# Scoring the first two query tiles of a head pair in one visit of TensorE

## What was changed

Tile 0 and tile 1 of a pair are scored in one visit, at the place where tile 0 was scored. A bank holds tile 0 in columns 0 to 127 and tile 1 in columns 128 to 383. One product of the identity with a mask of 384 columns per head (triangle, zeros, triangle) starts the bank, and the scores are added onto it. VectorE reads tile 0 after both tiles are there. The wide mask is built on GpSimd by three more instructions at the start. Steps with t = 1 are not scored on their own any more.

```diff
--- before.py
+++ after.py
@@ -44,6 +44,7 @@
 QN = [128, 128, 128, 128, 64]
 W = [q + n for q, n in zip(Q0, QN)]
 LAST = NT - 1
+AT = [0, P, 0, 0, 0]
 PAIRS = BH // 2
 STEPS = PAIRS * NT
 UNITS = 2 * NT - 1
@@ -121,6 +122,7 @@
         ident_b = sb("ident_b", [P, P], BF16, att)
         mask_b = sb("mask_b", [P, P], BF16, att)
         mask4_b = sb("mask4_b", [P, D], BF16, att)
+        mask2_b = sb("mask2_b", [P, 3 * P], BF16, att)
         lg = sb("lg", [P, TILES, E], F32, att)
         slot_i = sb("slot_i", [P, CAP], I32, att)
         slot_f = sb("slot_f", [P, CAP], F32, att)
@@ -406,7 +408,10 @@
                                  pattern=[[-1, P]], channel_multiplier=1))
             step(g.tensor_copy(ident_b[:], ident[:]))
             step(g.tensor_copy(mask4_b[0:64, :], mask_b[0:64, 0:64]))
-            g.tensor_copy(mask4_b[64:128, :], mask_b[64:128, 64:128]).then_inc(masks, 1)
+            step(g.tensor_copy(mask4_b[64:128, :], mask_b[64:128, 64:128]))
+            step(g.memset(mask2_b[:, P:2 * P], 0.0))
+            step(g.tensor_copy(mask2_b[:, 0:P], mask_b[:]))
+            g.tensor_copy(mask2_b[:, 2 * P:3 * P], mask_b[:]).then_inc(masks, 1)
             pool.wait_ge(masks, 1)
 
             for r in range(2):
@@ -521,7 +526,17 @@
                 if n >= 1:
                     pe.wait_ge(maxed, units_to(n - 1))
                 qs = slice(Q0[t], Q0[t] + P)
-                if t < LAST:
+                if t == 0:
+                    for hd in range(2):
+                        mm(bank(hd, 3 * P), ident_b[:], mask2_b[:], start=True, stop=False)
+                    for tt in range(2):
+                        for hd in range(2):
+                            r = slice(64 * hd, 64 * hd + 64)
+                            last = mm(bank(hd, W[tt], AT[tt]), q_t[r, p % 2, Q0[tt]:Q0[tt] + P], k_t[r, p % 2, 0:W[tt]],
+                                      start=False, stop=(tt == 1))
+                        if tt == 0:
+                            last.then_inc(scores, 1)
+                elif t < LAST:
                     for hd in range(2):
                         r = slice(64 * hd, 64 * hd + 64)
                         mm(bank(hd, W[t]), q_t[r, p % 2, qs], k_t[r, p % 2, 0:W[t]], start=True, stop=False)
@@ -600,7 +615,6 @@
             transposed(0, 0)
             transposed(0, 1)
             score(0)
-            score(1)
             pe.wait_ge(c0_a, 1)
             pe.wait_ge(c0_v, 1)
             spread_sums(256, S).then_inc(c0_ps, 1)
@@ -645,7 +659,7 @@
                     pe.wait_ge(pt_v, LAST * p + 2)
                     pe.wait_ge(v_in[p % 2], 48 * (p // 2 + 1))
                     times_v(p, pt1, 2, 0, G1, 5)
-                if n + 2 < STEPS:
+                if n + 2 < STEPS and (n + 2) % NT != 1:
                     score(n + 2)
 
             end = PAIRS - 1
@@ -1035,7 +1049,7 @@
             def maximum(n, u, hd):
 
                 p, t = divmod(n, NT)
-                dve.wait_ge(scores, n + 1)
+                dve.wait_ge(scores, n + 2 if t == 0 else n + 1)
                 if p == 0 and t == 0:
                     dve.wait_ge(c0_a if hd == 0 else c0_v, 1)
                 elif p == 0 and t == 2:
@@ -1047,7 +1061,7 @@
                 if n >= 3:
                     dve.wait_ge(pt_ps, units_to(n - 3))
                 if t < LAST:
-                    to, src, c = sc[:, n % 3, hd, 0:W[t]], bank(hd, W[t]), cb[:, p % 2, hd, 0:W[t]]
+                    to, src, c = sc[:, n % 3, hd, 0:W[t]], bank(hd, W[t], AT[t]), cb[:, p % 2, hd, 0:W[t]]
                 else:
                     to, src, c = sc[:, n % 3].rearrange("p h c -> p (h c)")[:, 0:S], bank(0, S), cb[:, p % 2, 2, :]
                 V.tensor_tensor_reduce(out=to, in0=src, in1=c, scale=1.0, scalar=3.0e38, op0=ALU.add, op1=ALU.min,
```

## What the kernel has to compute

```python
B, H, S, D = 2, 8, 576, 64
scores = np.matmul(q, k.transpose(0, 1, 3, 2)) / np.sqrt(D)
cum = np.cumsum(np.log(np.clip(f, 0.0001, 1.0)), axis=-1)
scores = scores + cum[:, :, :, None] - cum[:, :, None, :]
scores = np.where(causal, -1e9, scores)      # causal: key behind the query
attn = np.exp(scores - scores.max(-1, keepdims=True))
attn = attn / (attn.sum(-1, keepdims=True) + 1e-9)
x = np.matmul(attn, v)                       # then experts, then the dense block
```

## The kernel as it stood

| | before |
|---|---|
| median of 3 runs | 559.9 us |
| profiled execution, its own time | 560.21 us |
| its span in the profile | 558.4 us |
| TensorE granted clock, mean | 0.995 |
| TensorE busy (PE) | 543.1 us, 97% |
| VectorE busy (DVE) | 311.3 us, 56% |
| ScalarE busy (ACT) | 283.7 us, 51% |
| GpSimd busy (POOL) | 35.4 us, 6% |

### Its profile

The page is one execution under the profiler, slowest core; times in us unless marked ns, Lnnn a source line. Parts: engine busy times, 40 slices in busy tenths (PEclk is TensorE's granted clock), DMA queues, the critical chain, the costliest instruction groups (busy, mean ns, idle before and its releaser), DMA issues. The chain is left out here.

```text
span 558.4 us, 9165 instructions
## 1 busy us (share of the span) xinstructions
PE 543.1 (97%) x3554; PEld 476.7 (85%) x3554; DVE 311.3 (56%) x619; ACT 283.7 (51%) x552; POOL 35.4 (6%) x51
## 2 busy tenths in 40 slices
PE   8999999998999999999999999999999999999995
PEld 3566666666999999999999999999999999999993
DVE  4556666769474746557574846576544343453442
ACT  4667777747454544546373635565533433433340
POOL 5000000003602000000000000000000100020002
PEclk9999999999999999999999999999999999999999
DMA  5996473321680646362635443144100100000001
GB/s 118 248 259 179 114 228 99 98 76 57 202 309 3 194 153 221 113 225 76 227 112 193 159 152 136 67 156 124 39 0 1 56 1 0 2 38 21 1 0 56
DMA packets 51098, 63.00 MB, mean 113 GB/s; under 512 B 30512, under 2 KB 30544, under 8 KB 51056
## 3 DMA queue, kind: packets, MB, share of 16 engines
q1 hardware_dynamic: 48448, 57.38, 32.6%
q0 software_dynamic: 1520, 4.75, 2.4%
q10 hardware_dynamic: 1088, 0.30, 0.3%
HBM read 57.65 MB, written 4.77 MB: 112 GB/s over the span
## 5 line engine op out<-in xcount | busy, mean ns | idle before, releaser
L284 DVE TENSOR_TENSOR slot<-stage,slot 128x1024 fp32r<-128x1024 f32 x80 | 95.7, 1222 | 19.5 <-ACT slot L277 19.5
L990 ACT ACTIVATE act_t<-ps,half 128x384 f32<-128x384 f32 x48 | 27.9, 581 | 108.8 <-PE ps L776 108.8
L277 ACT ACTIVATE slot<-stage 128x1024 fp32r<-128x1024 f32 x80 | 81.6, 1052 | 2.0 <-DMA stage<-in_moe_w_out_dram 1.9
L1296 DVE SCALAR_TENSOR_TENSOR act_t<-act_t 128x384 f32<-128x384 f32 x48 | 26.8, 559 | 90.8 <-ACT act_t L990 90.7
L714 PE MATMUL ps<-xe,slot 128*128 128x288 f32 x256 | 75.3, 294 | 0.7 <-DVE xe L1219 0.7
L714 PE MATMUL ps<-hid,slot 128*128 128x288 f32 x256 | 75.6, 295 | 0.0
L715 PE MATMUL ps<-hid,slot 128*128 128x288 f32 x256 | 75.6, 295 | 0.0
L715 PE MATMUL ps<-xe,slot 128*128 128x288 f32 x256 | 75.6, 295 | 0.0
L716 PE MATMUL ps<-hid,slot 128*128 128x288 f32 x256 | 75.3, 294 | 0.0
L716 PE MATMUL ps<-xe,slot 128*128 128x288 f32 x256 | 75.3, 294 | 0.0
L951 ACT ACTIVATE hid<-ps 128x288 fp32r<-128x288 f32 x64 | 26.5, 414 | 91.0 <-PE ps L716 90.0
(11 more groups left out here) (164 smaller groups left out, 951.3 us busy)
## 6 DMA issues: line engine op xcount, KB each, us to landing
stage<-in_moe_w_dram SPq DMA_DIRECT2D x32, 1024.0 KB, 5.3
cb<-c_scratch SPq DMA_DIRECT2D x7, 576.0 KB, 3.9
stage<-in_moe_w_in_dram SPq DMA_DIRECT2D x6, 512.0 KB, 3.7
stage<-in_moe_w_out_dram SPq DMA_DIRECT2D x6, 512.0 KB, 3.7
x_sorted<-x_scratch SPq DMA_DIRECT2D x9, 258.0 KB, 4.7
q_nat<-in_q_dram SPq DMA_DIRECT2D x16, 128.0 KB, 2.7
v_nat<-in_v_dram SPq DMA_DIRECT2D x16, 128.0 KB, 2.5
cb<-c_scratch SPq DMA_DIRECT2D x14, 144.0 KB, 4.4
```

The costliest lines, as they stand in the source:

```text
L277: nc.scalar.activation(s[:, 0, at], stages[n_buf][:, at], ACT.Copy).then_inc(w_hi, 1)
L284: nc.vector.tensor_tensor(s[:, 1, at], stages[stage_of(g)[0]][:, at], s[:, 0, at].bitcast(F32), ALU.subtract).then_inc(w_lo, 1)
```

## Measured

New time over old: 1.0061, so slower.

The changed kernel took 563.18 us (median of 7 runs, 562.93 to 565.59) against 560.21 us for the kernel before in the same comparison: 1.0061 of its time, 95% interval 1.0042 to 1.0079, so 3.0 us slower by the medians and 3.4 by the ratio. Its profiled execution took 563.2 us with a span of 561.4 us at a mean granted clock of 0.999.

A forecast was written before the change was run, and what follows sets the result against it. The prediction took the attention stage to be bound at pair boundaries by hand-overs between TensorE, VectorE and ScalarE: seven boundaries at 0.5 us cost 3.5 us, the first pair gains 1.0, so +2.5 us gives 562.4 us, between 559.8 and 564.8.

The forecast's parts named there:

- The mechanism: At a pair boundary, scores of tile 1 delay the previous pair's transposes, then copy, maxima and tile 2's scores, by 0.5 us.
- the first pair's gain: In the first pair, the 0.60 us idle before the second visit goes; the sums start about 1.0 us earlier.
- That taking out the old second visit frees nothing: At pair boundaries, the old 0.55 us visit lay where TensorE would otherwise wait for copies; removing it there gains nothing.
- That a boundary costs 0.5 us: At each pair boundary, the joint visit lasts 1.0 to 1.1 us against 0.55, so the transposes start about 0.5 us later.
- That seven boundaries count and the first pair gives back 1.0 us: Over the attention stage, seven boundaries cost 7 x 0.5 = 3.5 us, less 1.0 us from the first pair: +2.5 us.
- That the wide mask is built on GpSimd well before it is needed: At the start, the extra mask building on GpSimd ends well before TensorE scores; no time was added for it.
- The way to the other side: Attention bound by TensorE's own work: 0.25 us saved per boundary plus 1.0 us, 557.2 us; chance 0.11 for faster by over 0.3%.

## Afterwards

### Why the prediction was right in its time, and where its terms were not

The forecast was 562.4 us, slower by 2.5 from 559.9, in a range of 559.8 to 564.8; measured were 563.18 us and a ratio of 1.0061 (1.0042 to 1.0079), slower by 3.0. The mechanism was the forecast one. Two terms of the sum were off, and their errors partly cancelled, so that the forecast came this close by luck: with the boundary's measured cost and the first pair's gain both in full, the sum is 7 x 0.79 - 0.9 = 4.6 us, a ratio of 1.0083, outside the interval.

**The main cause.** At the end of a pair TensorE transposes tile 3's probabilities; VectorE copies them, normalizes and takes the maxima of the next pair's tile 1. TensorE may score tile 2 only behind these maxima, and may transpose tile 4, which comes ahead of those scores, only when the copy has freed a bank. The second sets the time at the boundaries of pairs 0-1, 2-3 and 4-5 (a wait of 0.87 to 0.88 us in the changed kernel, and none behind it), the first at the others (at that of pairs 1 and 2 with a load besides, see below); both start at the copy. The prediction had tile 2's scores wait for the maxima alone. The change put tile 1's scores in front of those transposes. The visit there grew from 0.55 to 1.29 us, and the copy, the maxima and tile 2's scores all came 0.79 us later, in the trace at every boundary but one. With the joint visit moved behind the transposes, and VectorE's order to match, the kernel took 0.9993 of the time before (0.9977 to 1.0009), with the same products, the same wide mask and a wait for both tiles. That VectorE waits for both tiles before it reads tile 0 was not the cost: at the last boundary of the changed kernel it was done with tile 0 and then idled 0.50 us for the transposes.

**That taking out the old second visit frees nothing** was right. It ran while TensorE would have waited for the copies. With the visit left out of seven pairs the last boundary stayed at 3.42 us, the wait of 0.88 us stood in its place, and the kernel took 0.9998 of the time before (0.9980 to 1.0016). TensorE was 97% busy in the span and 0.76 us of its work at seven boundaries was free all the same.

**That a boundary costs 0.5 us** was too small: it costs 0.79. The step that failed is the joint visit's length, forecast as 1.0 to 1.1 us and measured as 1.29. I took 0.63 us for streaming the scores and 0.35 to 0.45 for the mask part, and the mask part was 0.42. What I left out is the pause behind products that use 64 rows of the array: 0.86 us pass from the first of them to the next kind of product, about 0.2 more than they stream. In the old visit that pause stood before the mask and was inside the 0.55; with the mask in front it stands before the transposes. The visit so grew by 0.74 us, and from the start of the transposes behind it to the copy it was 1.13 us instead of 1.08. With four masks of 128 columns behind the scores the 0.86 us stayed, the mask part fell to 0.23, the visit was 1.09 us, the boundary 3.97 instead of 4.21, and the kernel took 1.0035 of the time before (1.0023 to 1.0047). The Trainium skill, "TensorE: Matmul & The Clock Gate", section "Back-to-back issue gap", gives columns over 2.4 plus 2.5 ns as the isolated gap of one product at the full clock. By an estimate from it four masks of 128 columns would be 0.223 us, and the trace agrees with 0.23; two masks of 384 columns would be 0.325 us. The trace has 0.42 from the first mask to the first score product; the 0.1 us above the estimate would be the change of shape there.

**That seven boundaries count and the first pair gives back 1.0 us** was the other failed step. The sums behind the first pair's scores did move up by 0.9 us, close to the 1.0 forecast. But at the boundary of pairs 1 and 2 VectorE waits for a load of decay rows, 1.53 us before and 2.80 after. The changed kernel came there 1.96 us ahead and left 0.91 us ahead. Its lead at the first boundary had been 2.74 us: 0.72 lay ahead of the first scores, where the change does nothing; 0.90 was the first pair's gain; and 1.12 came behind the sums, above all in tile 2's products, which took 1.65 us at a low clock in the one profile and 0.92 in the other. So in the two profiled executions the first pair and the first two boundaries together gave 0.9 us, part of it chance, and the five boundaries behind the load cost 5 x 0.79 = 3.9: together the 3.0 us. Over all executions, 3.9 us would be a ratio of 1.0070, inside the interval. With the joint visit in pairs 3 to 7 alone the kernel took 1.0058 of the time before (1.0040 to 1.0076), which holds 1.0070 too; with it in pairs 1 and 2 alone 1.0006 (0.9992 to 1.0019), which leaves out two boundaries in full, 1.0029, though its median was 0.8 us above the kernel before; and in the first pair alone 1.0008 (0.9991 to 1.0024). The load does not take in all: it landed 0.69 us earlier in the changed kernel than before, and why is not shown. Nor is it always waited for: where the clock was low early on, TensorE came to that boundary later (38.32 us in the profile with the joint visit in pairs 1 and 2), and nothing was taken in. The row with that wait was in the trace before, and the prediction did not ask whether a wait for a load stood between its terms and the end.

**That the wide mask is built on GpSimd well before it is needed** was right: it was ready at 4.2 us, and TensorE's first scores started at 9.03.

**The way to the other side**, 557.2 us with 0.25 us saved per boundary, did not come: TensorE's busy time fell by 2.4 us, and nothing of that reached the end.

**Left open:** how much of the first pair's gain survives the wait for the load. The runs spread over 3.7 us with the joint visit in the first pair alone (558.65 to 562.34), more than the 1 us in question.

### What to carry to other kernels

Moving work of a busy engine is priced by what stands behind it at each place: ahead of the first link of a chain it costs its full length, and in a hole that the chain leaves it is free. So merging two visits can pay only at a place that nobody waits for, and even there it brought nothing that could be measured here (0.9993, 0.9977 to 1.0009). Before the terms of several stages are added up, look in the waits for a load between them and the end; it can take in gains and losses alike that come ahead of it (here about half of a lead of 2 us). A merged visit is not the sum of its streamed columns: count each change of shape or operand in it, also the last one.

### What the runs showed of the hardware

- A change from products on 64 rows to products on all 128 cost TensorE a pause of 0.2 us, whether masks or transposes followed. In the kernel before the next kind of product starts 0.43, 0.64, 0.85 and 1.06 us after the first of those with 128, 256, 384 and 512 columns per head: 0.21 us for each 128 columns, and 0.22 once. The way back, from the mask to the scores, cost about 0.1 us (0.42 us, where six widths of 128 columns would be 0.34 us by the 0.23 of four masks), and from the mask to the transposes nothing could be seen.
- Two heads on separate 64-row halves stream side by side: the four instructions of 512 columns take 1.13 us, and the two full-height ones of tile 4, with as many columns for one product as those have for each head, take 1.02 to 1.13. The Trainium skill, "TensorE: Matmul & The Clock Gate", section "Part 3: Packing small matmuls — row/col tiling", states that products on different row groups run concurrently; this trace agrees.
- The granted clock fell early in some executions. Before, by stretches of the profile (length, busy time of each engine, PEclk, DMA):

```profile
core 0: us, PE busy (x) PEld busy (x) DVE busy (x) ACT busy (x) POOL busy (x), PEclk, DMA share, GB/s
9.00:12.00 3.00, 1.79 (x15) 0.94 (x13) 1.33 (x6) 1.28 (x6) 0.86 (x3) 1.00 0.54 122
12.00:16.00 4.00, 4.00 (x12) 1.52 (x12) 1.18 (x5) 1.04 (x3) 1.32 (x2) 0.65 0.78 226
```

and after:

```profile
9.00:12.00 3.00, 2.97 (x16) 1.52 (x17) 1.11 (x6) 1.20 (x5) 1.28 (x6) 1.00 0.52 118
12.00:16.00 4.00, 3.25 (x20) 1.55 (x18) 2.10 (x10) 2.43 (x8) 1.32 (x2) 1.00 0.88 240
```

A mean of 0.65 means that most of the stretch was at 1.2 GHz and the rest at 2.4. In all four profiles with a separate second visit in the first pair the clock fell there (0.50 to 0.65), after 1.8 to 2.3 us of TensorE work from 9 to 12 us; of the four with the joint visit one fell (0.57). The joint visit closes the wait of 0.60 us, so it may keep the clock up. But the one that fell had 2.83 us of work from 9 to 12 us, and two that did not had 2.39. The mean clocks of all executions lean that way, without showing it: 0.994 or more in 25 of 36 with the joint visit in the first pair, and in 29 of 75 without it.
